# A second feature fold moved from the Fourier stage to the mix stage, and two exps placed one tile later

**Trace summary.** The page is one execution under the profiler, slowest core; times in us unless marked ns, Lnnn a source line. Parts: engine busy times, 40 slices in busy tenths (PEclk is TensorE's granted clock), DMA queues, the critical chain, the costliest instruction groups (busy, mean ns, idle before and its releaser), DMA issues.

```text
span 1555.7 us, 25385 instructions
## 1 busy us (share of the span) xinstructions
PE 1507.4 (97%) x9232; PEld 1357.4 (87%) x9232; DVE 906.4 (58%) x1620; ACT 593.1 (38%) x1108; POOL 480.8 (31%) x328
## 2 busy tenths in 40 slices
PE   4799999999999999998999999999999999999999
PEld 3799999999999999988888888888888888888887
DVE  6657464647464645389968677326842496226523
ACT  4565464645454555344434422223132223222121
POOL 3534242515151516588717323001210031002100
PEclk9999999999999999999999999999999999999999
DMA  9541415150505003287669975526562555246631
GB/s 197 123 109 45 111 42 117 35 121 30 121 30 121 30 30 92 94 309 261 207 203 347 379 252 197 178 95 230 176 230 95 202 192 188 95 149 216 200 124 68
DMA packets 197592, 235.18 MB, mean 151 GB/s; under 512 B 122565, under 2 KB 144262, under 8 KB 195462
## 3 DMA queue, kind: packets, MB, share of 16 engines
q1 hardware_dynamic: 196454, 234.09, 46.7%
q10 hardware_dynamic: 1056, 0.00, 0.0%
HBM read 173.23 MB, written 60.82 MB: 150 GB/s over the span
## 4 chain that ended last, share of the span: by engine, by line
PE 87%; DVE 8%; issue 2%; ACT 1%; SPq 1%; DMA 1%; DVEq 0%; POOL 0%; ACTq 0%
PE bank L332 27%; PE bank L334 26%; PE bank L333 26%; PE bank L927 2%; PE bank L954 2%; PE bank L1081 1%; PE bank L940 1%; DVE y_lo L1834 1%; PE bank L1093 1%; DVE kmix L1564 1%; DVE qmax L1616 1%; DVE kmix L1562 1%; DVE kmix L1566 0%; DMA x_scratch<-x2o 0%; ACT prev L1296 0%
## 5 line engine op out<-in xcount | busy, mean ns | idle before, releaser
L332 PE MATMUL bank<-ring,h_split 128*128 128x512 f32 x576 | 224.6, 390 | 0.0
L334 PE MATMUL bank<-ring,h_split 128*128 128x512 f32 x576 | 224.1, 389 | 0.0
L333 PE MATMUL bank<-ring,h_split 128*128 128x512 f32 x576 | 224.1, 389 | 0.0
L332 PE MATMUL bank<-uf,ring 128*128 128x512 f32 x512 | 201.7, 394 | 1.7 <-DVE uf L1904 1.7
L334 PE MATMUL bank<-uf,ring 128*128 128x512 f32 x512 | 199.6, 390 | 0.0
L333 PE MATMUL bank<-uf,ring 128*128 128x512 f32 x512 | 199.3, 389 | 0.0
L2184 POOL TENSOR_TENSOR unT<-unT 128x1024 f32<-128x1024 f32 x16 | 39.5, 2482 | 400.0 <-DVE uf L1972 305.7
L332 PE MATMUL bank<-sq_hi,wv_hi 128*128 128x288 f32 x512 | 160.8, 314 | 0.5 <-DVE sq_lo L1742 0.3
L332 PE MATMUL bank<-xk_hi,wk_hi 128*128 128x288 f32 x512 | 154.6, 302 | 6.6 <-DVE sq_lo L1742 4.8
L1747 DVE SCALAR_TENSOR_TENSOR bank<-bank,relu 128x288 f32<-128x288 f32 x128 | 59.2, 462 | 171.9 <-ACT relu L1336 171.7
L333 PE MATMUL bank<-xk_lo,wk_hi 128*128 128x288 f32 x512 | 152.0, 297 | 0.0
(11 more groups left out here) (218 smaller groups left out, 3536.4 us busy)
## 6 DMA issues: line engine op xcount, KB each, us to landing
ring<-w_scratch SPq DMA_DIRECT2D x176, 512.0 KB, 4.2
w_scratch<-ring SPq DMA_DIRECT2D x28, 512.0 KB, 5.1
kn<-in_k SPq DMA_DIRECT2D x64, 144.0 KB, 3.2
vn<-in_v SPq DMA_DIRECT2D x64, 144.0 KB, 3.6
x_scratch<-x2o SPq DMA_DIRECT2D x64, 144.0 KB, 2.0
x2f_scratch<-x2f SPq DMA_DIRECT2D x32, 288.0 KB, 2.7
x2fT<-x2f_scratch SPq DMA_DIRECT2D x8, 1152.0 KB, 7.8
un<-u_scratch SPq DMA_DIRECT2D x9, 1024.0 KB, 7.6
```

Source lines behind the costliest of these rows:

```text
L332: nc.tensor.matmul(out_, l_hi, r_hi, start=first, stop=False)
L333: nc.tensor.matmul(out_, l_hi, r_lo, start=False, stop=False)
L334: return nc.tensor.matmul(out_, l_lo, r_hi, start=False, stop=last)
```

**Old kernel.**

| what | value |
|---|---|
| time, median of 3 runs (lowest, highest) | 1563.14 us (1562.39, 1563.76) |
| the profiled execution's own time | 1557.48 us |
| its span | 1555.7 us |
| TensorE busy, whole span | 1507.4 us, 97% |
| VectorE, ScalarE, GpSimd busy | 906.4, 593.1, 480.8 us |
| 110 to 618 us (mix): TensorE, GpSimd busy of 508.0 us | 506.99, 184.05 us |
| 640 to 795 us (Fourier): TensorE, VectorE, GpSimd busy of 155.0 us | 142.58, 133.18, 107.08 us |

**Task.**

```python
def _attn_ref(q, k, v):                      # 8 batches, 8 heads, 576 tokens, 64 features
    q_s = softmax(q, axis=-1); k_s = softmax(k, axis=2)
    kv = np.einsum('bhsd,bhse->bhde', k_s, v)
    return np.einsum('bhsd,bhde->bhse', q_s, kv)

def _moe_ref(x, mu_k, mu_r, w_k, w_v, w_r):  # 512 -> 1024 -> 512
    x_prev = np.concatenate([np.zeros((B, 1, D)), x[:, :-1, :]], axis=1)
    xk = mu_k * x + (1.0 - mu_k) * x_prev
    xr = mu_r * x + (1.0 - mu_r) * x_prev
    k = np.maximum(xk @ w_k, 0.0)
    return 1.0 / (1.0 + np.exp(-(xr @ w_r))) * (k * k @ w_v)

def _moe2_ref(x, w_ch1, w_ch2):              # 512 -> 2048 -> 512
    u = x + np.real(np.fft.fft(np.fft.fft(x, axis=1), axis=2))
    un = (u - mean(u)) / np.sqrt(var(u) + 1e-06)
    return u + np.maximum(un @ w_ch1, 0.0) @ w_ch2
```

**Patch.** The second fold over the features is done in `fold_features`, before the tokens are folded: ten GpSimd operations a half (two of them on one partition) in place of four, with semaphores between dependent ones, and five `x2f` blocks in place of four. The stores of `x2f` become four of 144 KB a half in place of two of 288 KB, the first pair ahead of the last two stores of `x2o`. In the Fourier stage `fold_edge` and `fold_mirror` fall away, `fold_class` works on two or three blocks in place of four, all four classes go to GpSimd, and VectorE keeps `fold_tokens`, after the fifth `y_rest` in place of the second. GpSimd does `q_sub` and `q_norm` ahead of `fold_features`. The second load of `x2T` is issued after the first store of `u`. In the first half the two `k_exp` of batch 1 follow tiles 5 and 6 in place of 4 and 5. The products of TensorE keep their number and shapes; the feature table changes in one row.

```diff
     def fold_class(e, b, c):
...
-        far = x[:, :, HALF - first:HALF - first - count:-1]
-        e.tensor_tensor(fold[:, :, class_at[c]:class_at[c + 1]], x[:, :, first:first + count], far,
-                        ALU.subtract if c in (1, 2) else ALU.add).then_inc(odd_folded if c else even_folded, 1)
-
-    def fold_edge(e, b, c):
...
-    def fold_mirror(e, b, c):
...
+        e.tensor_tensor(g_parts(fold, c), g_parts(x, c, slice(first, first + count)),
+                        g_parts(x, c, slice(HALF - first, HALF - first - count, -1)),
+                        ALU.subtract if c in (1, 2) else ALU.add).then_inc(class_done, 1)
...
                 sp.wait_ge(x2f_made, 2 * m + (p + 1))
-                sp.dma_start(x2f_dram[b, :, p::2, at], x2f[:, p]).then_inc(x2f_stored[p], DMA)
+                for s, k in (((1, 0), (0, 2)), ((2, 1), (3, 3)))[p]:
+                    sp.dma_start(x2f_dram[b, :, k, at], x2f[:, s]).then_inc(x2f_stored[p], DMA)
...
-        load_x2T(1)
...
-                if q == 0 and 1 <= b < B - 1:
+                if q == 0 and b < B - 1:
                     load_x2T(b + 1)
...
                     if begin and f in (5, 6):
+                        k_exp(1, f - 5)
                         scale_prev(0, 1, range(2 * f - 10, 2 * f - 8))
...
-                        if f in ((4, 5) if begin else (2, 3)):
-                            k_exp(b + 1, f - (4 if begin else 2))
+                        if not begin and f in (2, 3):
+                            k_exp(b + 1, f - 2)
...
                 y_rest(b, i)
                 if not last:
-                    if i == 1:
+                    if i == 4:
                         fold_tokens(dve, b + 1, 0)
-                    if i == 3:
-                        fold_class(dve, b + 1, 0)
-                    if i == 4:
-                        fold_edge(dve, b + 1, 0)
-                    if i == 5:
-                        fold_mirror(dve, b + 1, 0)
...
                 add_u(b, q)
-                if not last and q == 0:
-                    fold_edge(dve, b + 1, 1)
-                    fold_mirror(dve, b + 1, 1)
...
         def fold_features(m):
+            less, even, odd, far_even, far_odd = (x2f[:, s] for s in range(5))
+            pool.wait_ge(x2_made, 4 * m + 2)
             for p in range(2):
-                pool.wait_ge(x2_made, 4 * m + (2 * p + 2))
-                after(pool, x2f_stored[p], DMA * m)
-                pool.tensor_tensor(x2f[:, p, 0], x2o[:, 2 * p], x2o[:, 2 * p + 1], ALU.add)
-                pool.tensor_tensor(x2f[:, p, 1], x2o[:, 2 * p + p], x2o[:, 2 * p + 1 - p], ALU.subtract).then_inc(x2f_made, 1)
+                after(pool, x2f_stored[p], 2 * DMA * m)
+            pool.tensor_tensor(even, x2o[:, 0], x2o[:, 1], ALU.add)
+            pool.tensor_tensor(odd, x2o[:, 0], x2o[:, 1], ALU.subtract)
+            pool.wait_ge(x2_made, 4 * m + 4)
+            pool.tensor_tensor(far_even, x2o[:, 2], x2o[:, 3], ALU.add)
+            pool.tensor_tensor(far_odd, x2o[:, 3], x2o[:, 2], ALU.subtract).then_inc(x2f_step, 1)
+            pool.wait_ge(x2f_step, 2 * m + 1)
+            pool.tensor_tensor(less, even, far_even, ALU.subtract)
+            pool.tensor_tensor(even, even, far_even, ALU.add).then_inc(x2f_made, 1)
+            pool.wait_ge(x2f_made, 2 * m + 1)
+            pool.tensor_tensor(far_even, odd, far_odd, ALU.subtract)
+            pool.tensor_tensor(odd, odd, far_odd, ALU.add).then_inc(x2f_step, 1)
+            pool.wait_ge(x2f_step, 2 * m + 2)
+            pool.tensor_tensor(odd[0:1], x2o[0:1, 0], x2o[0:1, 1], ALU.subtract)
+            pool.tensor_tensor(far_even[0:1], x2o[0:1, 2], x2o[0:1, 3], ALU.subtract).then_inc(x2f_made, 1)
...
         def fourier(b):
             if b + 1 < B:
                 fold_tokens(pool, b + 1, 1)
-                for c in range(1, CLS):
+                for c in range(CLS):
                     fold_class(pool, b + 1, c)
-                for c in range(2, CLS):
-                    fold_edge(pool, b + 1, c)
-                for c in range(2, CLS):
-                    fold_mirror(pool, b + 1, c)
```

More of the change, by code:

```diff
@@ L106, in build @@
     start.close()
-    stage_gap = sb(one, "stage_gap", [P, 512])
+    stage_gap = sb(one, "stage_gap", [P, 512 - HALF])
     x2o = sb(one, "x2o", [P, NC, HALF])
-    x2f = sb(one, "x2f", [P, 2, 2, HALF])
+    x2f = sb(one, "x2f", [P, 5, HALF])
     omu = sb(one, "omu", [P, 2, NC])
@@ L237, in build @@
     sum_done, diff_done2 = sem("sum_done"), sem("diff_done2")
-    even_folded, odd_folded = sem("even_folded"), sem("odd_folded")
-    even_ready, odd_ready = sem("even_ready"), sem("odd_ready")
+    x2f_step = sem("x2f_step")
+    class_done = sem("class_done")
     g_hi_done, g_lo_done = sem("g_hi_done"), sem("g_lo_done")
@@ L554, in fold_tokens, with g_parts @@
         near, far = x2fT[:, :, 0:HALF], x2fT[:, :, HALF:S]
[L555 to L558, removed]
+        after(e, class_done, CLS * b - (0 if g else 2))
         e.tensor_tensor(ed[:, g, :, 0:HALF], near, far, ALU.subtract if g else ALU.add).then_inc(diff_done2 if g else sum_done, 1)
-    def class_ready(e, b, c):
-        e.wait_ge(odd_ready if c > 1 else even_ready, 2 * b + c % 2 + 1)
+    def g_parts(x, c, of=None):
+        of = of or slice(class_at[c], class_at[c + 1])
+        return x[:, 2:4, of] if c % 2 else x[:, 0:3, of]
     def fold_class(e, b, c):
@@ L570, in fold_class @@
         count = class_at[c + 1] - class_at[c]
-        far = x[:, :, HALF - first:HALF - first - count:-1]
-        e.tensor_tensor(fold[:, :, class_at[c]:class_at[c + 1]], x[:, :, first:first + count], far,
-                        ALU.subtract if c in (1, 2) else ALU.add).then_inc(odd_folded if c else even_folded, 1)
-    def fold_edge(e, b, c):
-        e.wait_ge(*((odd_folded, 5 * b + c) if c else (even_folded, 3 * b + 1)))
-        e.memset(fold[0:1, 2 if c % 2 else 3, class_at[c]:class_at[c + 1]], 0.0).then_inc(odd_folded if c > 1 else even_folded, 1)
-    def fold_mirror(e, b, c):
[L580 to L587, removed]
+        e.tensor_tensor(g_parts(fold, c), g_parts(x, c, slice(first, first + count)),
+                        g_parts(x, c, slice(HALF - first, HALF - first - count, -1)),
+                        ALU.subtract if c in (1, 2) else ALU.add).then_inc(class_done, 1)
     def x_bank(q):
@@ L699, in load_x2T @@
             for c in range(NC):
-                sp.wait_ge(x2_stored[c], DMA * 2 * (b + 1))
+                sp.wait_ge(x2_stored[c], DMA * 2 * (B if b == 1 else b + 1))
             if b > 1:
                 sp.wait_ge(x_full, NT * (b - 1))
-            sp.dma_start((x2T_odd if b % 2 else x2T)[:], x2_dram[b]).then_inc(x2T_in[b % 2], DMA)
+            sp.dma_start((x2T if b % 2 else x2T_odd)[:], x2_dram[b]).then_inc(x2T_in[b % 2], DMA)
         def load_x2fT(b):
             for p in range(2):
-                sp.wait_ge(x2f_stored[p], DMA * 2 * (b + 1))
+                sp.wait_ge(x2f_stored[p], 2 * DMA * 2 * (b + 1))
             sp.dma_start(x2fT[:], x2f_dram[b]).then_inc(x2fT_in, DMA)
@@ L1093, in turn_x2 @@
                     mm = pe.transpose(x_bank(q)[0:TOK, c * P:(c + 1) * P],
-                                      (x2T_odd if b % 2 else x2T)[:, c, 2 * TOK * j + g:2 * TOK * (j + 1):2],
+                                      (x2T if b % 2 else x2T_odd)[:, c, 2 * TOK * j + g:2 * TOK * (j + 1):2],
                                       (flip if c % 2 else ident)[:])
@@ L1114, in features @@
                     middle = a == 0 and odd == 0
-                    mm = split3(y_bank(i)[0:rows, of], g_hi[:, 2 * odd, tok], g_lo[:, 2 * odd, tok],
+                    mm = split3(y_bank(i)[0:rows, of], g_hi[:, 2 * a + odd, tok], g_lo[:, 2 * a + odd, tok],
                                 feat_hi[:, a, 0, of], feat_lo[:, a, 0, of], True, not middle)
                     if middle:
-                        pe.matmul(y_bank(i)[0:rows, of], g_hi[:, 1, tok], feat_hi[:, 0, 1, of], start=False, stop=False)
-                        mm = pe.matmul(y_bank(i)[0:rows, of], g_lo[:, 1, tok], feat_hi[:, 0, 1, of], start=False, stop=True)
+                        pe.matmul(y_bank(i)[0:rows, of], g_hi[:, 2, tok], feat_hi[:, 0, 1, of], start=False, stop=False)
+                        mm = pe.matmul(y_bank(i)[0:rows, of], g_lo[:, 2, tok], feat_hi[:, 0, 1, of], start=False, stop=True)
                 mm.then_inc(y_full, 1)
@@ L1378, in split_fold @@
             after(act, y_full, TILES * b)
-            class_ready(act, b, c)
+            act.wait_ge(class_done, CLS * b + c + 1)
             act.copy(g_parts(g_hi, c), g_parts(fold, c)).then_inc(g_hi_done, 1)
@@ L1721, in gated @@
                 after(dve, x2_stored[c], DMA * m)
-                after(dve, x2f_made, 2 * m - (1 - c // 2))
+                after(dve, x2f_made, 2 * m)
                 dve.tensor_tensor(x2o[:, c], bank[c][:, 0:HALF], gate[:, c], ALU.mult).then_inc(x2_made, 1)
@@ L1852, in add_u @@
                 for p in range(2):
```

(18 more changed lines are left out.)

**Estimate beforehand.** The prediction took TensorE to bound the kernel almost everywhere, with its waits in the Fourier stage to be won. Its terms, 6.9 + 0.3 - 2.5 = 4.7 us, gave 1558.4 us, with a range of 1553.5 to 1563.0.

**After the run.** The changed kernel took 1575.74 us (median) beside 1562.39 us for the kernel before. The changed kernel is slower by about 1%; a gain of 0.3% was forecast. In the profiled executions (1575.02 us, with a span of 1573.2 us, beside 1557.48 and 1555.7 us) the difference is 17.5 us.

A forecast was written before the change was run, and what follows sets the result against it.

The forecast's parts named there:

- GpSimd works 184 us there, so the longer fold hides.: In the mix: TensorE, busy 506.99 of 508.0 us, waits for nobody, so six more GpSimd operations a half cost nothing.
- The waits for y would go, about 0.9 us in each of six batches.: Fourier stage: removing VectorE's folds saves about 0.9 us of y and 0.25 us of ds waits a batch, 6.9 us.
- The first add waits for the stores of the folded features, at a price of 2.5 us.: Start of the Fourier stage: x2f stores start about 5 us later, delaying the first add_u; 2.5 us of TensorE time lost.
- In the first half the wait of 3.4 us stays, and 0.3 us may be won.: First half: TensorE's 3.4 us wait behind sq_lo stays, VectorE being late; the later exps may free 0.3 us.
- The strongest way to a slower kernel: Fourier: late stores and x2T load cost 8 us, y waits shrink 4 us; about 1567 us (slower by over 0.2%: 0.10).

**Why the prediction was wrong.**

The main cause of the loss is the place of one GpSimd operation, the subtraction of q's maxima at the start of each batch. The change puts it ahead of the fold (its description says so; the lines of the diff that do it are among those left out there). There it runs beside VectorE's maxima over k, and VectorE stands still meanwhile: one maximum takes 4.43 us in place of 1.72 us, and TensorE waits 15.6 us in six batches where it waited 1.0 us. With the lower clock that follows three of these waits (about 1.7 us of work each), the mix lost 19.4 us. The kernel before with this order as its only edit lost the same: 1578.34 us beside 1559.92 us, and 582.3 us in place of 562.9 us for the stretch of the mix. The changed kernel with VectorE's two maxima swapped, so that the overlap cannot occur, took 1558.91 us beside 1563.43 us (0.9970 of the kernel before, 0.9951 to 0.9989).

- *"GpSimd works 184 us there, so the longer fold hides."* This step failed: the mix, for which the prediction put no loss, lost 19.4 us. It argued from the busy share of the mix (184 of 508 us) and from TensorE waiting for nobody; TensorE did wait 1.0 us there, for these same maxima, and so had no slack behind them. The share is an average: at the start of a batch GpSimd's work is dense, and two other engines wait for it or stand still beside it. The prediction priced the longer fold and passed over the change of order that came with it.
- The order was not moved for nothing, and putting it back does not mend the kernel. With fold and subtraction in the old order the changed kernel took 1574.35 us beside 1559.92 us: the subtraction, now behind ten operations in place of four, came late, ScalarE stood 3.75 us before the exp of q, and TensorE waited 13.3 us for the low part of the square. With the old order and the exp moved back by four tiles it took 1557.51 us beside 1563.43 us (0.9973, 0.9958 to 0.9989). So with the longer fold neither of the two orders tried is free unless a neighbour moves too.
- *The waits for y would go, about 0.9 us in each of six batches.* The waits did go: they fell from 8.0 to 1.9 us, and those for `ds`, apart from one of 3.34 us behind the late stores, from 3.4 to 1.8 us, 7.7 us in all where 6.9 us were forecast. How much of that the moved folds did is not separated: for about 13.6 us TensorE ran at the lower clock, and there it waited for no y. And the stage did not get shorter by it. In the two repaired kernels, too, the stretch behind the mix took 898.7 and 901.8 us beside 900.6 us before; that they end 0.3% below the kernel before, the size of gain that was forecast, is not shown to come from these waits.
- *The first add waits for the stores of the folded features, at a price of 2.5 us.* The mechanism is in the trace, its size was too small: VectorE waited 5.53 us for these stores in place of 1.38 us, TensorE 3.34 us, and then TensorE was granted the lower of its clocks for about 13.6 us, which would take 6.8 us of work (half of that, an estimate). The Fourier stage and the MLP together came out 0.4 us shorter, where the prediction's terms (6.9 less 2.5 us) made 4.4 us. A run that left out the second fold of the last half had no such wait of TensorE, but a wait of 1.81 us for a load just before, and a lower clock for about 20 us; it was no faster. What made the clock fall in either case was not isolated. TensorE's waits in this stage became 3.7 us shorter in all (y 6.1 us shorter, `ds` and the load 2.4 us longer), and in the 145 us behind the mix it was idle 4.0 us less and busy 4.0 us more (134.87 us in place of 130.90). So what the waits gave, TensorE's longer busy time took back; that it is longer because of the lower clock fits, and then the clock cost about 4 us and not the 6.8 us of the estimate.
- *In the first half the wait of 3.4 us stays, and 0.3 us may be won.* The wait stayed at 3.4 us. The mix's first output came 1.5 us earlier, but over the runs it came anywhere from 89.5 to 93.9 us, so the two moved exps cannot be judged from this; they were not tried alone.
- *The strongest way to a slower kernel* was put in the Fourier stage, at 1567 us. The time ended on that side by another mechanism, in the mix, and beyond it.

The Trainium skill, in "SBUF — State Buffer", section "Who interferes with whom", says that "A DVE instruction with two SBUF inputs contends with a GpSimd instruction that reads SBUF" (DVE is VectorE); the page's section "Summary: rules for kernel authors" adds that the one which issues second blocks fully until the first is finished. The trace agrees on the first: the maximum has two inputs in SBUF and takes 1.22 us with GpSimd idle, 4.43 us beside the subtraction; and where the maximum was first, the subtraction took 3.68 us in place of 2.76 us. On the second the trace goes further: the maximum stayed blocked beyond the subtraction, through the fold operation behind it. The section "Who interferes with whom" also says that a reduce (`tensor_reduce`) on VectorE never contends on this chip; the trace agrees, as VectorE's reduce over q took 1.74 us beside a GpSimd operation in the changed kernel and 1.74 us with GpSimd idle where the two maxima were swapped.

**What to carry to other kernels.**

When a change moves an operation in one engine's order, look in the timeline at what runs beside it in its new place, on the engines that share something with it, and at who waits for it in the old one; the busy share of the stage answers neither. An engine that is idle nearly two thirds of a stage, as GpSimd was here before the change, can still have no room in the 10 us that matter. A repair that puts a move back should be tested too: here the old order had become as costly as the new, and only moving a neighbour (VectorE's maxima over k before those over q, or ScalarE's exp later) brought the time below that of the kernel before (1558.91 and 1557.51 us beside 1563.43 us).

**What the runs showed of the hardware that was not expected.**

- Cutting the long operation of GpSimd into three of a third each did not let VectorE in between them: its maximum took 4.00 us in place of 4.43 us, and ended after all three. In the changed kernel the maximum let not only the subtraction pass but also the fold operation behind it. Between the operations of the fold, in the kernel before, the two engines took turns, one operation each. What makes the difference was not found.
- An operation of GpSimd on one partition took as long here as one on 128: the two edge operations of the fold (1x288) took 0.80 us each, those on 128x288 0.80 us too. The two edges are 1.6 us of every fold.
- TensorE stayed at half its clock for about 13.6 and about 20 us while the profile shows it busy throughout (5.00 of 5.00 us, 3.00 of 3.00 us), behind waits of 3.34 and 1.81 us; behind a wait of 2.44 us in the mix it was at half for about 3.4 us (twice 1.7), and in three of the six batches the clock did not fall at all.
